# Order of w_out's sums, the token passes and the ramp-weight preparation in a fused attention and two-layer MLP kernel

**Profile.** How to read it: one execution, slowest core, us unless ns; L and a number is a source line. 1 busy time by engine, 2 the same in 40 slices (tenths; PEclk the granted TensorE clock), 3 DMA queues, 4 the chain that set the end, 5 groups by cost and what they waited for, 6 DMA issues and landing times.

```text
span 1501.1 us, 26417 instructions
## 1 busy us (share of the span) xinstructions
PE 1468.7 (98%) x10232; PEld 1312.8 (87%) x10232; DVE 853.5 (57%) x1595; ACT 784.9 (52%) x1610; POOL 775.8 (52%) x833
## 2 busy tenths in 40 slices
PE   5899999999999999999999999999999999999998
PEld 3788889889898988998988988888988888898887
DVE  3898787878878786887723533342252343324222
ACT  3654545454444545445555655565464565556554
POOL 1586666766666676666544534344344344343342
PEclk8999999999999999999999999999999999999999
DMA  8858979898887987797473363453336337335241
GB/s 305 310 208 310 329 244 330 269 295 267 265 296 251 333 260 229 248 304 234 147 269 113 127 203 99 147 182 117 130 119 201 108 98 232 98 122 166 98 145 45
DMA packets 162765, 309.76 MB, mean 206 GB/s; under 512 B 14160, under 2 KB 102224, under 8 KB 162640
## 3 DMA queue, kind: packets, MB, share of 16 engines
q0 software_dynamic: 48240, 163.34, 33.7%
q1 hardware_dynamic: 114400, 144.72, 28.6%
HBM read 263.45 MB, written 44.56 MB: 205 GB/s over the span
## 4 chain that ended last, share of the span: by engine, by line
PE 92%; DVE 4%; DMA 1%; ACT 1%; issue 1%; SPq 0%; POOL 0%; DVEq 0%; ACTq 0%
PE bank L558 85%; PE bank L642 3%; DMA wi_raw<-w_in 1%; DVE yl_raw L978 1%; PE bank L609 1%; PE bank L572 1%; PE bank L592 1%; PE bank L619 1%; DVE wy_raw L1013 1%; PE bank L630 1%; PE bank L581 1%; DVE yl_raw L964 0%; DVE g_lo L958 0%; DVE xl L1032 0%; DMA k_in<-kT 0%
## 5 line engine op out<-in xcount | busy, mean ns | idle before, releaser
L1157 POOL TENSOR_TENSOR g3l<-g3l_raw,g3h 128x384 fp32r<-128x384 f32 x192 | 198.7, 1035 | 430.6 <-ACT g3h L878 430.3
L1043 DVE TENSOR_TENSOR total<-bank,kept 128x384 f32<-128x384 f32 x192 | 107.0, 557 | 470.1 <-PE bank L558 243.9
L1112 POOL TENSOR_TENSOR yl<-yl_raw,yh 128x576 fp32r<-128x576 f32 x168 | 241.0, 1435 | 139.8 <-ACT yh L820 139.0
L558 PE MATMUL bank<-yh,wy 128*128 128x288 f32 x1344 | 305.6, 303 | 7.6 <-DVE x L997 5.1
L558 PEld LDWEIGHTS bank<-yh,wy 128*128 128x128 f32 x1344 | 225.2, 188 | 35.2 <-issue 34.6
L558 PE MATMUL bank<-a_hi,g_hi 128*128 128x288 f32 x768 | 230.4, 300 | 7.0 <-DVE yl_raw L964 4.2
L558 PE MATMUL bank<-wo3h,g3l 128*128 128x512 f32 x576 | 227.8, 396 | 0.0
L558 PE MATMUL bank<-xh,wi_lo 128*128 128x384 f32 x672 | 227.4, 338 | 0.0
L558 PE MATMUL bank<-xh,wi_hi 128*128 128x384 f32 x672 | 227.3, 338 | 0.0
L558 PE MATMUL bank<-wo3h,g3h 128*128 128x512 f32 x576 | 226.9, 394 | 0.0
L558 PE MATMUL bank<-xl,wi_hi 128*128 128x384 f32 x672 | 226.9, 338 | 0.0
(11 more groups left out here) (96 smaller groups left out, 2621.4 us busy)
## 6 DMA issues: line engine op xcount, KB each, us to landing
wy<-wy_scratch POOLq DMA_DIRECT2D x147, 512.0 KB, 4.8
w_raw<-w_gate SPq DMA_DIRECT2D x48, 512.0 KB, 4.8
w_raw<-w_val SPq DMA_DIRECT2D x48, 512.0 KB, 6.4
wi_hi<-w_scratch POOLq DMA_DIRECT2D x47, 512.0 KB, 4.0
wi_lo<-w_scratch POOLq DMA_DIRECT2D x47, 512.0 KB, 4.7
wi_hi<-w_scratch POOLq DMA_DIRECT2D x47, 384.0 KB, 5.4
wi_lo<-w_scratch POOLq DMA_DIRECT2D x47, 384.0 KB, 5.8
wy_scratch<-wy SPq DMA_DIRECT2D x21, 512.0 KB, 6.8
```

The source lines that it names most:

```text
L558: done = e.matmul(out, a, b, start=first and c == 0, stop=last and c == n - 1, skip_group_check=again)
L1043: e.tensor_tensor(total[t % 2][:, :], sums[k != 1][:, 0:TT], kept[(0, 2, 1, 3)[k]][:, :], ALU.add).then_inc(sems["sum"], 1)
L1112: e.tensor_tensor(yl[c][:, :, :], y[c][:, :, :], yh[c][:, :, :].bitcast(F32), ALU.subtract).then_inc(sems["yl"], 1)
L1157: e.tensor_tensor(gl[t % GR][:, :], ramp_raw[t % GR][:, :], gh[t % GR][:, :].bitcast(F32), ALU.subtract).then_inc(sems["gl"], 1)
```

**Timings so far.**

- median of three runs: 1500.03 us (1499.71 to 1503.08)
- profiled execution, its own time: 1502.85 us
- its span: 1501.1 us
- TensorE busy: 1468.7 us (98%)
- VectorE busy: 853.5 us (57%)
- ScalarE busy: 784.9 us (52%)
- GpSimd busy: 775.8 us (52%)
- mean granted TensorE clock: 0.995

**Computes.**

```python
x = attn(q, attn(p, k, v), attn(p, k, v))        # 8 batches, 8 heads, 576 tokens, head size 64, 32 packed keys
x = x.transpose(0, 2, 1, 3).reshape(4608, 512)
g = x @ w_gate                                   # 512 -> 1536
x = (silu(g) * (x @ w_val)) @ w_out              # 1536 -> 512
h = x @ w_in                                     # 512 -> 2048
g = where(h >= 1, h, where(h <= -1, 0, (h + 1) ** 2 / 4))
return g @ w2_out                                # 2048 -> 512
```

**Change tried.** The sums of w_out's first chunk (`mix_wy` 0) run on GpSimd: two in the head, two in slot 0. The eight sums of the other chunks stay on VectorE at other slots and come after the products and folds of their slot, in a new list `behind`; round 7's `mix_x` and `cut_x_lo` go to that list too. `load_wy_raw` 1 is issued one slot earlier, and the last parts of w_out's cutting come one to three slots later. In round 1 `prep` moves from slots 5 to 15 to slots 13 to 23, and its store from slot 16 to slot 23.

```diff
--- before.py
+++ after.py
@@ -42,10 +42,9 @@
 CUT_Y = {0: ((1, 3),), 1: ((1, 4),), 2: ((1, 5),), 3: ((1, 6),), 4: ((0, 0),), 6: ((0, 1),), 7: ((0, 2),)}
 NY_W = 7 * CHUNKS
 RING_Y = 8
-MIXED_WY = ((1, 0, 0), (2, 0, 1), (3, 0, 2), (4, 0, 3), (8, 1, 0), (9, 1, 1), (10, 1, 2), (11, 1, 3),
-            (18, 2, 0), (20, 2, 1), (20, 2, 2), (22, 2, 3))
+MIXED_WY = ((7, 1, 0), (8, 1, 1), (8, 1, 2), (11, 1, 3), (18, 2, 0), (20, 2, 1), (22, 2, 2), (23, 2, 3))
 MADE_WY = ((0, 0), (1, 5), (2, 6), (3, 1), (4, 2), (5, 3), (7, 4), (9, 7), (10, 8), (11, 9), (12, 12), (13, 13), (13, 10),
-           (15, 11), (17, 14), (20, 15), (21, 16), (23, 17), (23, 18), (24, 19), (25, 20))
+           (15, 11), (17, 14), (21, 15), (23, 16), (24, 17), (25, 18), (26, 19), (27, 20))
 
 NF = DF2 // P
 NPAIR = NF // 2
@@ -131,6 +130,7 @@
         stage("scores2", 0, 0), stage("scores2", 0, 1)
         put("load_q", 1)
         stage("back", 0, 0)
+        put("mix_wy", 0, 0), put("mix_wy", 0, 1)
         stage("exp2", 0, 0), stage("back", 0, 1)
         stage("exp2", 0, 1), stage("norm2", 0, 0), stage("norm2", 0, 1)
         self.build()
@@ -169,34 +169,41 @@
             at[19].append(("cut_a", x, 0))
             at[21].append(("cut_a", x, 1))
         else:
-            for k, slot in enumerate((2, 5, 5, 6)):
-                at[slot].append(("mix_x", 0, k))
-            for k, slot in enumerate((10, 13, 14, 18, 20, 21, 22)):
+            for k, slot in enumerate((10, 12, 14, 16, 18, 20, 22)):
                 at[slot - 1].append(("cut_x_hi", 0, k))
-                at[slot].append(("cut_x_lo", 0, k))
             at[4].append(("load_wo3", 0))
             for c in range(2):
                 at[(11, 21)[c]].append(("cut_wo3", 0, c))
         if r == B - 2:
             at[18].append(("load_x", 0))
         at[1].append(("load_w2", r))
-        for k, slot in enumerate((5, 5, 6, 7, 13, 13, 15) if r else (15, 15, 16, 18, 20, 22, 23)):
+        for k, slot in enumerate(((15, 15, 16, 18, 20, 22, 23), (13, 13, 14, 15, 19, 21, 23))[r] if r < 2 else (5, 5, 6, 7, 13, 13, 15)):
             at[slot].append(("prep", r, k))
         if r == 1:
             at[0].append(("store_w2", 0))
         if r:
-            at[16].append(("store_w2", r))
+            at[23 if r == 1 else 16].append(("store_w2", r))
         if r == 0:
             at[0][:0] = ("turn2", 0, 2), ("cut_a", 0, 1)
-            at[4].append(("load_wy_raw", 1))
+            at[0] += ("mix_wy", 0, 2), ("mix_wy", 0, 3)
+            at[3].append(("load_wy_raw", 1))
             at[13].append(("load_wy_raw", 2))
         if r < 2:
-            for slot, m, k in MIXED_WY:
-                if slot // SLOTS == r:
-                    at[slot % SLOTS].append(("mix_wy", m, k))
             for slot, i in MADE_WY:
                 if slot // SLOTS == r:
                     at[slot % SLOTS].append(("cut_wy", i))
+        return at
+
+    def behind(self, r):
+
+        at = [[] for _ in range(SLOTS)]
+        for slot, m, k in MIXED_WY if r == 0 else ():
+            at[slot].append(("mix_wy", m, k))
+        if r == B - 1:
+            for k, slot in enumerate((2, 4, 6, 8)):
+                at[slot].append(("mix_x", 0, k))
+            for k, slot in enumerate((10, 12, 14, 16, 18, 20, 22)):
+                at[slot].append(("cut_x_lo", 0, k))
         return at
 
     def multiply_y(self, g, c):
@@ -227,7 +234,7 @@
                 if 0 <= g < NY and CHUNK * g + AT_Y[PRODUCTS_Y[c]] == s]
 
     def round(self, r):
-        at = self.plan(r)
+        at, behind = self.plan(r), self.behind(r)
         banked = ("scores1", "soft1", "exp1", "turn1", "recip1", "pack", "pack_T", "scores2", "back", "exp2", "norm2", "turn2")
         for slot in range(SLOTS):
             s = r * SLOTS + slot
@@ -243,6 +250,8 @@
                     self.put(name, *args)
             for g, c in self.multiplied_at(s):
                 self.multiply_y(g, c)
+            for name, *args in behind[slot]:
+                self.put(name, *args)
 
     def product(self, q, name):
         self.put("product", q, name)
@@ -996,7 +1005,7 @@
                             q.wait_ge("kept_y", 8 * g + 2 * kept_n + d + 1)
                             e.tensor_tensor(part, acc[2 * (product in ("P2", "P4")) + d][:, 0:HALF], part, ALU.add
                                             ).then_inc(sems["sum_y"], 1)
-                elif name == "mix_wy":
+                elif name == "mix_wy" and args[0]:
                     m, k = args
                     s1, s4, s2, s3 = [wy_mix[(7 * m + c) % RING_Y][:, 1] for c in (1, 2, 3, 4)]
                     i = 7 * m + (1, 3, 2, 4)[k]
@@ -1082,6 +1091,17 @@
                     q.wait_ge("recip2", 3 * k + 3)
                     e.tensor_tensor(weights, weights, stat2[k % 3][:, 2, 0:n * H, None].broadcast_to([P, n * H, M]),
                                     ALU.mult).then_inc(sems["a_ready"], 1)
+                elif name == "mix_wy" and args[0] == 0:
+                    m, k = args
+                    s1, s4, s2, s3 = [wy_mix[(7 * m + c) % RING_Y][:, 1] for c in (1, 2, 3, 4)]
+                    q.wait_ge("wy_raw", 16 * (m + 1))
+                    a11, a12, a22 = wy_block(0), wy_block(5), wy_block(6)
+                    a21 = wy_raw[:, 0:2, 2 * P:4 * P]
+                    if k in (1, 2):
+                        q.wait_ge("mixed_wy", 4 * m + k)
+                    to, of, with_, op = ((s1, a21, a22, ALU.add), (s2, s1, a11, ALU.subtract), (s4, a12, s2, ALU.subtract),
+                                         (s3, a11, a21, ALU.subtract))[k]
+                    e.tensor_tensor(to, of, with_, op).then_inc(sems["mixed_wy"], 1)
                 elif name == "cut_wy":
                     i, = args
                     q.wait_ge("wy_hi", made_wy(i))
```

**Predicted.** The prediction took TensorE, busy 98% of the span, as the bound. Its terms 2.0 + 1.6 + 1.5 + 5.0 = 10.1 us, less about 1 us, took 1500.0 us to 1491 us, range 1488 to 1496.

**Effect.** About level: a run takes 0.4% less time than it did.

| | before | after |
|---|---|---|
| median of 5 runs | 1500.10 us (1499.71 to 1503.08) | 1494.89 us (1493.67 to 1497.61) |
| profiled execution, its own time | 1502.85 us | 1497.61 us |
| its span | 1501.1 us | 1495.4 us |
| TensorE busy | 1468.7 us | 1468.2 us |
| span less TensorE's busy time | 32.4 us | 27.2 us |

The ratio is 0.996, 95% interval 0.9948 to 0.9972: 5.2 us less by the medians. The direction was forecast and the time lies in the range, but of the 9.1 us of net gain some 4 did not come. One detail of the change: the last six parts of w_out are cut one or two slots later, none of them three.

What follows compares the result with a forecast made beforehand.

Steps and rivals of the forecast that it cites:

- 9.1 us of net gain: Whole kernel: gains of 10.1 us less about 1 us lost again, taking 1500.0 us to 1491 us.
- Only rounds 0 and 1: Whole kernel: the change can win only TensorE's idle time and lost clock in the first two rounds; elsewhere nothing.
- TensorE is the bound: Whole span: TensorE is busy for 98% of it, and the change leaves its instructions alone.
- First chunk's sums on GpSimd: Between 42 and 60 us: TensorE idles 2.5 us, mostly behind silu steps queued after w_out's sums on VectorE; 2.0 us back.
- Sums behind the folds: VectorE's folds free accumulators sooner: 1.6 us back at 75 us, 1.5 us from the remaining waits on folds.
- the 1 us that the forecast gave back: About 1 us lost where VectorE waits for a product before a sum, or shares time with GpSimd's added work.
- Ramp weights eight slots later: At 150 us: wi_raw's load has long landed, so 3.3 us of TensorE idling and 1.7 us of clock return, 5.0 us.
- The strongest way to no gain: Round 2's wi_raw load lands late, the 5 us stall repeats, VectorE loses the rest: 1501 us (within 0.3%: 0.10).

**Why the direction was right and the gain too large.**

**What made the gain.** The change took 5.2 us off 1500.1 us (ratio 0.996). Some four fifths of this gain come from VectorE being freer in round 0. TensorE waited for VectorE's gated steps and folds, which stood behind the sums of w_out's parts; the changed kernel's lead (how much earlier its ScalarE operations start than the same ones before) is 4.6 us by 83 us and 3.9 us after round 1. With only the moved preparation undone the kernel had the same ratio, 0.996.

**Only rounds 0 and 1, said the forecast: 1.0 us came in round 7.** There the change puts the mixing and splitting of the ramp's first block behind the folds too, and the lead grows from 3.9 us at 661 us to 4.9 us at 726 us. The forecast put this at nothing. Every kernel that had this edit gained 1.0 us or more in that stretch, and in the one without it (only the preparation moved) the lead stayed at 3.5 us. The edit wasn't run alone. That TensorE is the bound held: its busy time is 1468.7 us before and 1468.2 after.

**First chunk's sums on GpSimd, forecast 2.0 us: right at that place.** TensorE's idle time between 42 and 60 us went from 2.54 to 0.40 us. With these sums put back on VectorE the waits of 1.43 and 1.10 us came back, and the lead at 143 us was 1.8 us smaller (2.9 us, if both are counted from 39.8 us).

**Sums behind the folds, forecast 1.6 + 1.5 us: nearly right.** The wait of 1.8 us at 75 us is gone. Between 100 and 130 us TensorE's idle time went only from 2.8 to 2.0 us, and between 75 and 100 us it grew from 0.0 to 0.8 us, near the 1 us that the forecast gave back. No run had this edit alone: these are readings of the traces before and after.

**Ramp weights eight slots later, forecast 5.0 us: this step failed.** In round 1 ScalarE stood 5.5 us for wi_raw, the raw ramp weights, and the forecast took that wait as the only thing late at 150 us. GpSimd's queue, in which 1.61 us of TensorE's 3.3 us of idle time arose already before, wasn't in it. The wait is gone, yet from 143 to 166 us the changed kernel loses 0.5 us. In its place TensorE idles 3.0 us, and the clock is at half for 6 us behind it. TensorE waits there for the low part of y, the factor that is multiplied by w_out. The subtraction that makes it stands in GpSimd's queue behind a load of a part of w_out from scratch, and the load waits for the part's store to land. So a second late transfer was ready to hold the same product. Three runs show this. With the scratch loads behind these subtractions in every slot, and nothing else different, the changed kernel went to 0.9918 of the kernel before. With 2.3 MB of ramp-weight transfers moved past the last stores it went to 0.9919. In each the 3.0 us wait shrank to 0.2 us, the clock stayed up, and some 5 us of lead came in that stretch: the 5.0 us that the forecast had put on the preparation. With the preparation moved alone in the kernel before, 3.6 us came, and a wait of 1.7 us behind a store of w_out's parts appeared.

**The wait for wi_raw had a second cure in the same change.** With the preparation put back at its old slots, and the rest of the change kept, wi_raw's loads landed at 136.9 us instead of 150.0, and ScalarE didn't wait for them. The change cuts w_out's last parts later, so that three of their stores stood behind these loads in SyncE's queue, and not one, and were late in exchange. With five of the cuts back the loads landed at 145.9 us, 9 us later.

**What was ruled out.** That the later cuts alone make the stores late. With five of these six cuts back at their old slots the stall remained (2.75 us, ratio 0.9953), as the last store then stood in SyncE's queue behind wi_raw's loads, whose two issues took 8.1 us.

**The strongest way to no gain** had the wi_raw stall coming again in round 2. It didn't: the lead stays at 4.0 us from 194 to 323 us. The loss was in round 1 itself.

That the time still lies in the forecast's range of 1488 to 1496 us owes something to luck: its largest term brought nothing, and the 1.0 us of round 7 wasn't in its sum. Not settled: how far the bytes ahead of the last stores, beside their place in SyncE's queue, make them late. With the 2.3 MB moved away they were issued 5 us earlier and took as long to land.

**What to carry to other kernels.**

When a stall is to be removed from a stretch in which the DMA engines are full, look in every queue for the next transfer that lands late there, before counting the whole stall as gain. An in-order engine that issues loads behind a semaphore should have the work that others wait for ahead of them: here this one reordering was worth 0.4% of the kernel's time (0.9918 against 0.996), with no instruction added or removed. Moving the issue of one transfer can also make another one late: the later stores let wi_raw's loads through and came behind them. Gains ahead of such a stretch can be swallowed: the changed kernel was 1.8 us ahead of the kernel with the first sums on VectorE at 143 us, and 0.4 us at 166 us (one trace of each).

**What the runs showed of the hardware.**

One sum on VectorE took 4.25 us in the changed kernel, where the shortest of its line took 0.67 us, while GpSimd worked nearly without a gap. VectorE, then GpSimd:

```profile
113.63 4.25 DVE L1022 TENSOR_TENSOR wy_raw<-wy_raw 128x512 f32<-128x512 f32 x1
```

```profile
114.06 1.30 POOL L1158 TENSOR_TENSOR wi_lo<-wi_lo_raw,wi_hi 128x512 fp32r<-128x512 f32 x1
115.29 0.57 POOL L1120 DMA_DIRECT2D wy<-wy_scratch  x1
115.88 1.44 POOL L1132 TENSOR_TENSOR yl<-yl_raw,yh 128x576 fp32r<-128x576 f32 x1
```

It ended at 117.88 us, 0.56 us after GpSimd's operation at 115.88 had ended, and 1.05 us of TensorE's remaining waits (at 118.3 us) stand right behind it. The Trainium skill, "SBUF — State Buffer", section "Who interferes with whom", says that a VectorE instruction with two SBUF inputs contends with a GpSimd instruction that reads SBUF; the trace agrees, with 4.25 us against 0.67. Where the sum began first, GpSimd was the slower one: at 121.25 us the sum took 0.67 us, and GpSimd's subtraction for y, begun at 121.40, took 1.81 us, against 1.44 for the one above.

The granted clock fell to 0.50, the 1.2 GHz level, from 150 to 156 us behind the idle 3.03 us of the changed kernel, and cost nearly as much as the wait itself: 5.40 us of matmuls at half rate are 2.7 us (an estimate). A longer wait didn't mean a longer loss: behind 3.80 us of idle time, with the preparation put back, the clock was at 0.50 for 3 us, from 151 to 154. Behind the 1.74 us wait of the kernel with the preparation moved alone it stayed at 1.00.
